# The softmax product moved from VectorE to GpSimd

## The diff under test

The function `norm` is split. VectorE keeps the sum's small constant and the reciprocal, now called `sums`, at the same place in its order. The multiplication of the exponentials with the reciprocal, five per head, becomes a function of GpSimd, which waits for the reciprocal and signals the transposes. It has the lag of `norm` and stands first in GpSimd's step.

```diff
--- before.py
+++ after.py
@@ -571,6 +571,17 @@
             pool.tensor_tensor(WRS[:, :, NE:2 * NE], WRAW[:], WRS[:, :, 0:NE].bitcast(F32),
                                ALU.subtract).then_inc(s_rl, 1)
 
+            def norm(i, j, u):
+
+                par = j % 2
+                pool.wait_ge(s_rec, heads(i, j, NU, u + 1))
+                settle(pool)
+                for t in UNITS[u]:
+                    r = ROWS[t]
+                    p = PRB[0:r, POS[t]:POS[t] + KEYS[t]]
+                    last = pool.tensor_scalar(p, p, PREC[0:r, par, t:t + 1], None, ALU.mult)
+                last.then_inc(s_norm, 1)
+
             def q_lo(i, j):
                 pool.wait_ge(s_qkhi, heads(i, j, 1, 1))
                 par = j % 2
@@ -596,6 +607,8 @@
             q_lo(-1, 0)
 
             def work(i, lag, kind, a, b):
+                if kind == "S" and behind(i, lag, "norm"):
+                    norm(i, a, b)
                 if (kind, b) == ("S", 3) and head_exists(i, a + 1) and behind(i, lag, "q_lo"):
                     q_lo(i, a + 1)
                 if (kind, b) == ("T", 0) and behind(i, lag, "v_lo"):
@@ -775,7 +788,7 @@
                         op0=ALU.add, op1=ALU.min, accum_out=NEGMAX[0:r, par, t:t + 1])
                 last.then_inc(s_bias, 1)
 
-            def norm(i, j, u):
+            def sums(i, j, u):
 
                 par, t, r, k = j % 2, UNITS[u][0], ROWS[UNITS[u][0]], len(UNITS[u])
                 dve.wait_ge(s_exp, heads(i, j, NU, u + 1))
@@ -783,12 +796,6 @@
                     .then_inc(s_den, 1)
                 dve.wait_ge(s_den, heads(i, j, NU, u + 1))
                 dve.reciprocal(PREC[0:r, par, t:t + k], PDEN[0:r, par, t:t + k]).then_inc(s_rec, 1)
-                dve.wait_ge(s_rec, heads(i, j, NU, u + 1))
-                for t in UNITS[u]:
-                    r = ROWS[t]
-                    p = PRB[0:r, POS[t]:POS[t] + KEYS[t]]
-                    last = dve.tensor_scalar(p, p, PREC[0:r, par, t:t + 1], None, ALU.mult)
-                last.then_inc(s_norm, 1)
 
             def turned_lo(i, j, u):
                 dve.wait_ge(s_pth, heads(i, j, NU, u + 1))
@@ -828,7 +835,7 @@
                         dve.tensor_tensor(place, y, place, ALU.add).then_inc(s_ya, 1)
 
                 if kind == "S" and behind(i, lag, "norm"):
-                    norm(i, a, b)
+                    sums(i, a, b)
                 if (kind, b) == ("S", 3) and head_exists(i, a + 1) and behind(i, lag, "k_lo"):
                     k_lo(i, a + 1)
                 if kind == "G" and behind(i, lag, "silu"):
```

## The computation

```python
scores = scale * np.matmul(q, k.transpose(0, 1, 3, 2))
log_f = np.log(np.clip(f, 0.0001, 1.0))
cum = np.cumsum(log_f, axis=-1)
decay = cum[:, :, :, None] - cum[:, :, None, :]
scores = np.where(causal, -1000000000.0, scores + decay)
scores = scores - np.max(scores, axis=-1, keepdims=True)
attn = np.exp(scores)
attn = attn / (np.sum(attn, axis=-1, keepdims=True) + 1e-09)
return np.matmul(attn, v).astype(np.float32)
...
silu = g * (1.0 / (1.0 + np.exp(-g)))
return (silu * val @ w_out).astype(np.float32)
...
for e in range(E):
    h = np.maximum(x @ w1[e], 0.0)
    ye = h @ w2[e]
    out += P[:, e:e + 1] * ye
```

## Where the time went without the edit

| what | value |
|---|---|
| time, median of 3 runs | 2345.33 us (2343.52 to 2345.54) |
| profiled execution, its own time | 2345.35 us |
| its span in the trace | 2343.6 us |
| mean granted TensorE clock | 0.991 |
| TensorE (PE) busy | 2287.9 us, 98% |
| VectorE (DVE) busy | 1072.9 us, 46% |
| ScalarE (ACT) busy | 615.3 us, 26% |
| GpSimd (POOL) busy | 434.2 us, 19% |

### Its profile

How to read it: one execution, slowest core, us unless ns; L and a number is a source line. 1 busy time by engine, 2 the same in 40 slices (tenths; PEclk the granted TensorE clock), 3 DMA queues, 4 the chain that set the end, 5 groups by cost and what they waited for, 6 DMA issues and landing times.

```text
span 2343.6 us, 34757 instructions
## 1 busy us (share of the span) xinstructions
PE 2287.9 (98%) x13138; PEld 2121.2 (91%) x13138; DVE 1072.9 (46%) x2392; ACT 615.3 (26%) x1348; POOL 434.2 (19%) x287
## 2 busy tenths in 40 slices
PE   5799999999999999999999999999999999999999
PEld 4699999999999899999999999999999999999998
DVE  7888989989765253322222222222222222222222
ACT  5655555555432211111111111111111111111110
POOL 2244344343352101001010010101101010010100
PEclk9799999999999999999999999999999999999999
DMA  4333333333420010001101011010100101011001
GB/s 131 77 90 98 101 101 101 88 108 101 149 82 10 1 37 1 36 1 36 37 1 36 1 37 36 1 37 1 37 22 16 37 1 37 1 36 37 1 28 54
DMA packets 27612, 107.86 MB, mean 46 GB/s; under 512 B 6368, under 2 KB 10464, under 8 KB 22272
## 3 DMA queue, kind: packets, MB, share of 16 engines
q1 hardware_dynamic: 27456, 105.62, 14.3%
HBM read 95.58 MB, written 5.31 MB: 43 GB/s over the span
## 4 chain that ended last, share of the span: by engine, by line
PE 91%; DVE 5%; issue 2%; ACT 1%; DMA 1%; DVEq 0%; POOL 0%; SPq 0%; ACTq 0%
PE psum L980 87%; PE psum L1045 2%; PE psum L1023 1%; DVE probs L772 1%; DVE probs L790 1%; DMA qk_raw<-qk 1%; DVE probs_t_lo L796 1%; DVE x L828 0%; DVE qk_split L803 0%; DVE xl L809 0%; ACT qk_split L653 0%; DVE prob_rec L785 0%; ACT probs L639 0%; DVE gated_hi L851 0%; DVE gated_lo L854 0%
## 5 line engine op out<-in xcount | busy, mean ns | idle before, releaser
L726 ACT ACTIVATE hidden_hi<-psum 128x384 fp32r<-128x384 f32 x384 | 189.0, 492 | 1309.8 <-PE psum L980 1309.7
L980 PE MATMUL psum<-xh,u_hi 128*128 128x384 f32 x1536 | 514.9, 335 | 0.0
L980 PE MATMUL psum<-xh,u_lo 128*128 128x384 f32 x1536 | 514.3, 335 | 0.0
L980 PE MATMUL psum<-xl,u_hi 128*128 128x384 f32 x1536 | 513.7, 334 | 0.0
L922 DVE SCALAR_TENSOR_TENSOR hidden_lo<-psum,hidden_hi 128x384 fp32r<-128x384 f32 x384 | 214.0, 558 | 601.3 <-ACT hidden_hi L726 601.3
L980 PE MATMUL psum<-u_hi,hidden_lo 128*128 128x512 f32 x1152 | 450.1, 391 | 0.0
L980 PE MATMUL psum<-u_lo,hidden_hi 128*128 128x512 f32 x1152 | 449.9, 391 | 0.0
L980 PE MATMUL psum<-u_hi,hidden_hi 128*128 128x512 f32 x1152 | 448.7, 390 | 0.0
L960 DVE SCALAR_TENSOR_TENSOR acc<-psum,route_p,acc 128x512 f32<-128x512 f32 x252 | 189.3, 751 | 479.5 <-PE psum L980 479.5
L593 POOL TENSOR_TENSOR u_lo<-u_raw,u_hi 128x1024 fp32r<-128x1024 f32 x64 | 153.5, 2398 | 1336.3 <-ACT u_hi L678 1329.6
L980 PEld LDWEIGHTS psum<-xh,u_hi 128*128 128x128 f32 x1536 | 288.4, 188 | 4.1 <-issue 0.2
(11 more groups left out here) (101 smaller groups left out, 2707.7 us busy)
## 6 DMA issues: line engine op xcount, KB each, us to landing
u_raw<-w_expert SPq DMA_DIRECT2D x16, 2048.0 KB, 8.1
g_raw<-w_gated SPq DMA_DIRECT2D x24, 1024.0 KB, 5.2
qk_raw<-qk SPq DMA_DIRECT2D x64, 288.0 KB, 4.7
g_raw<-w_gated SPq DMA_DIRECT2D x24, 512.0 KB, 3.6
k_hi_cum<-qk_split SPq DMA_DIRECT2D x32, 144.0 KB, 2.3
out<-acc SPq DMA_DIRECT2D x18, 256.0 KB, 2.0
v_raw<-v_main SPq DMA_DIRECT2D x32, 128.0 KB, 2.3
v_raw<-v_tail SPq DMA_DIRECT2D x32, 16.0 KB, 2.4
```

Source lines behind the costliest of these rows:

```text
L726: act.activation(HH[:, hb, f, :], bank(f, CH), ACT.Relu).then_inc(s_hh, 1)
L980: last = pe.matmul(out_ap, a, b, start=start and i == 0, stop=stop and i == len(passes) - 1)
```

## Measured

New time over old: 1.0528, so slower.

The kernel takes 2468.74 us (median of 4 runs, 2467.91 to 2472.68) against 2345.43 us before (median of 4, 2343.52 to 2346.17): 123.3 us longer, a ratio of 1.0528 with a 95% interval of 1.0515 to 1.0542.

What follows compares the result with a forecast made beforehand. TensorE was taken to set the pace beside the gated product. Waits of 2 to 2.3 us at 24 heads, about 50 us, less 5 to 8 in the first batch, gave near +43: 2388 us, 80% between 2350 and 2425.

Steps and rivals of the forecast that it cites:

- Beside a full TensorE the relief of VectorE is worth next to nothing: Interleaved part, TensorE busy 147.5 of 150 us: taking at most 2.6 us a head off VectorE gains almost nothing.
- The last block's product comes too late because `q_lo` stands ahead of it: Last block of each head: product queues behind next head's `q_lo` on GpSimd; transposes could start some 2.4 us late.
- The transposes wait 2 to 2.3 us a head, about 50 us in 24 heads: Last block's transposes, interleaved part: TensorE, with nothing else in its order, waits 2 to 2.3 us each, about 50 us.
- The product itself: Last block's multiplication on GpSimd, after `q_lo`: an estimated 1.0 to 1.5 us, judged by a 512-column subtraction of 1.36 us.
- The first term of that sum: Last block of the head read: `q_lo` waits for ScalarE's split until 383.03, ends at 385.11; transposes had started at 383.95.
- The first batch wins 5 to 8 us: First batch, without the gated product, VectorE busy 82.5 of 100 us: relieving it returns 5 to 8 of 20 us.
- The forecast's own rival of 2335 us: Last block's transposes hardly wait, only the first batch's relief remains: about 2335 us; chance of over 0.2% faster 0.10.

## Looking back

### Why the prediction was wrong

The direction held, and so did the mechanism in the interleaved part; its size did not, nor did the sign in the first batch. Forecast were 2388 us, 43 us slower, in a range of 2350 to 2425 us; measured were 2468.7 us, 123.3 us slower. The main cause of the outcome is the place of the last block's product in GpSimd's order in the interleaved part. It stands behind `q_lo`, the low part of q of the next head, and at most heads behind `g_lo` too, the low part of a piece of the gated product's weights. `q_lo` waits for ScalarE first, and TensorE waits for the product. With the order alone changed, so that this product came ahead of both, the kernel took 2369.3 us in place of 2468.7, with the same five multiplications a head on GpSimd.

- **Beside a full TensorE the relief of VectorE is worth next to nothing**: right. With the last product alone put back on VectorE, which is then still relieved of four, the interleaved part took 502.0 us against 503.3 before. The relief itself was read a little low: put at 2.6 us a head at most, from 0.51 us for the product of 576 keys; in the trace before, the five means add up to 2.9 us, as the product of 128 x 512 took 0.85.
- **The last block's product comes too late because `q_lo` stands ahead of it**: right. The Trainium skill, Perfetto Trace Analysis, section Tensor Engine Instruction, says that ScalarE, VectorE and GpSimd are strict FIFO; the trace agrees: GpSimd stood idle from 167.9 to 169.6 us with the reciprocal ready, since `q_lo` came next.
- **The transposes wait 2 to 2.3 us a head, about 50 us in 24 heads**: this step failed. The waits were 82.8 us, at 21 of the 24 heads, 3.4 a head on the mean, and the interleaved part lost 104.7 us, 4.4 a head. Three terms were mis-sized.
  - `g_lo`: named (1.4 us where a piece stands between), but left out of the mean. In the trace after it stands between `q_lo` and the product at 14 heads, which wait 5.0 us on the mean; the six heads with `q_lo` alone wait 1.8 or 2.1 us, near what was forecast. The head from which the sum was read is one of the 14: `g_lo` followed `q_lo` there already in the trace before (385.07 us), and the same head waits 4.48 us after, in place of 2.4. Fourteen pieces of 1.3 us are 18 us. A direct test is the run with `q_lo` alone put behind the product: with `g_lo` still ahead, the interleaved part took 548.0 us, with `g_lo` behind it too 507.4.
  - The product itself: put at 1.0 to 1.5 us, it took 1.8 us on the mean, some 0.5 us a head more.
  - The clock: not in the sum. After the wait at 174.6 us TensorE ran at 0.62 of full clock for 5.4 us, so mostly at 1.2 GHz, and its busy time in this part grew by 29.7 us, more than a quarter of the part's loss. The Trainium skill, TensorE: Matmul & The Clock Gate, Part 1, says that the default state is throttled at 1.2 GHz and activity releases it; the trace agrees, as a low stretch stands at 17 of the 21 waits, and the clock is back at 0.99 where the waits are gone.
- The first term of that sum, how late `q_lo` ends, was about right, though it was read from one head, at 384 us: 1.2 us. Over the 24 heads of the trace before it is 1.0 us on the mean (from nothing at the first head of a batch to 2.5 us). A wait for `q_lo` alone, added to the kernel before, cost 33.9 us, 1.4 us a head with the clock's share.
- **The first batch wins 5 to 8 us**: wrong in sign. It lost 17.7 us. VectorE was the busiest engine there (68.8 of 77.1 us) and was relieved, but a head takes 13.5 us on the mean in place of 11.7, and the first one comes 4.8 us later. In the head looked at, the products, with `q_lo` and `v_lo` (the low part of v) between them, made a row of 8.2 us on GpSimd that the chain of waits follows. (The forecast's own rival of 2335 us lay 2 us under what a gain of 5 to 8 us leaves of 2345.) With the last product alone on GpSimd the eighth head's last transposes started 1.5 us late; with the other four there, 19.3 us late.

So of the 123.3 us, 104.7 are the interleaved part and 17.7 the first batch. Within the interleaved part the product on the slower engine, with nothing ahead of it, costs 4.1 us; with `g_lo` ahead of it 40.6 us more, and with `q_lo` ahead of both another 60.0 us, each with the clock's share in it. These shares hold for this order of putting things back; in another they could divide otherwise. That the first batch's loss comes from the other four products is shown; the way it comes about is not. With those four on GpSimd and the last one on VectorE that batch lost as much, but there the products took only 12.6% of the chain of waits (of one head, 88 to 100 us), and TensorE was busy 71.5 us at a clock of 0.70, against 56.0 us at 0.82 before. Which of the four products it is, and what order would win it back, was not tried.

### What to carry to other kernels

Moving work to an idle engine moves it into that engine's queue: ask what stands ahead of it there and what those instructions wait for, before counting its duration. One late product of 1.8 us a head cost 105 us on an engine that was busy 58% of the time, and one step earlier in the order won all but 4 us of it back, with the engine busy 67%. List everything that stands ahead of it at every head or tile of the loop, not only the instruction that is always there, and add to each wait of TensorE what the lower clock takes after it.

### What the runs showed of the hardware

- On GpSimd a multiplication by a per-partition scalar, with one tile as input, took longer than a subtraction of two tiles: 1608 against 1334 ns for 128 x 512. The longest product (64 x 576) took 1.81 us on the mean where VectorE took 0.58 us. The Trainium skill, GPSIMD Engine Reference, section 4.1, says that one-input elementwise work there is roughly at line rate; the trace disagrees for this operation, whose mean grew by (1608 - 613) / 384 = 2.6 ns a column between the groups of 128 and 512 columns, and by 2.5 ns between 128 and 384, where VectorE's grew by 1.1 ns (from 287 to 557 ns).
- Two subtractions of 64 x 576, `q_lo` on GpSimd and that of `qk_split` from `qk_raw` on VectorE, lengthen each other, and the one that starts first keeps its time. `q_lo` took 1.42 us at 77.9 us, with no such neighbour; at 169.6 us, where VectorE's began 0.04 us ahead, VectorE's took 0.76 us and `q_lo` 1.97. In the trace before, at 233.1 us, `q_lo` began 0.04 us ahead: it took 1.42 us and VectorE's 1.99.
